# From chunk 1 on, weighted sums stay transposed and go by DRAM to channel order; POOL gates, divides and splits them; three attention starts move

### What does this kernel compute?

```python
# mLSTM attention, B=2, H=8, S=768, D=40, step by step over t
C = f_stab * C + i_stab * outer(v_t, k_t)
n = f_stab * n + i_stab * k_t
h_tilde = C @ q_t
denom = max(abs(n . q_t), 1.0)
y_t = sigmoid(o_gate_t) * h_tilde / denom
# two feed-forward layers over the 1536 tokens x 320 channels
x = y as (B*S, H*D)
x = ((x @ w_a) * (x @ w_b)) @ w_out       # w_a, w_b 320x1536
out = leaky(x @ w_in, 0.01) @ w_out2      # w_in 320x2048
```

### What was edited?

For chunk 0 nothing changes. From chunk 1 on (`FIRST_T`) the transposes and VectorE's gating are left out. The sync engine's queue takes the norm rows to one row for each head, stores the transposed sums to a DRAM scratch and loads them back with one channel on each partition (channels 0 to 255 as two halves of a 512-column block, the last 64 channels with one batch on each half of the partitions). VectorE takes the reciprocal of the norms, the queue stores them broadcast over the 40 channels of a head and loads them back in the same order. POOL multiplies by the output gate (which the host now lays out by channel), then by the reciprocals, and makes the high and low parts. Waits on y or x0 become waits on the copies of the transposed sums. `START` moves for chunk 1 from 13 to 12 and for chunk 3 from 35 to 33.

```diff
@@ -56,6 +56,13 @@
+FIRST_T = 1
+ROUND = 2 * B * L
+NEXT_GROUP = [first for first, _ in SPANS1]
@@ -84,7 +91,7 @@
 
 
 
-START = {1: 13, 2: 24, 3: 35, 4: 47, 5: 56}
+START = {1: 12, 2: 24, 3: 33, 4: 47, 5: 56}
 STEP_AT = (0, 1, 2, 3, 4, 5, 6, 8)
 
 GATES_PARTS_AT = (0, 2, 4)
@@ -129,6 +136,8 @@
 def build(nc, gates0_d, gates_row_d, gates_ch_d, qk_d, tok_d, o_d, w1_d, w2_d, out_d):
     a_scratch = nc.dram_tensor("a_scratch", (LATER, BH, L), F32, kind="Internal").ap()
     e_scratch = nc.dram_tensor("e_scratch", (LATER, BH, L), F32, kind="Internal").ap()
+    y_scratch = nc.dram_tensor("y_scratch", (NCH - FIRST_T, DM, B, L), F32, kind="Internal").ap()
+    r_scratch = nc.dram_tensor("r_scratch", (NCH - FIRST_T, DM, B, L), F32, kind="Internal").ap()
 
     ctx = ExitStack()
     with ctx:
@@ -234,6 +243,8 @@
         den = sb(att, "den", [P, H])
         den_neg = sb(att, "den_neg", [P, H])
         rden = sb(att, "rden", [P, H])
+        norm = sb(att, "norm_by_head", [P, L])
+        norm_neg = sb(att, "norm_negated", [P, L])
         att.close()
 
         gates0_in = sem("gates0_in")
@@ -439,6 +458,14 @@
             heads = slice(HU * j, HU * (j + 1))
             engine.dma_start(qk[half(b), 0, :, heads], qk_d[0, half(b), :, heads]).then_inc(qk0_in[j], 16)
 
+        def by_channel(buf):
+
+            return buf[:, 0:ROUND], [buf[half(b, HALF), ROUND:ROUND + L] for b in range(B)]
+
+        y_ch = x0[:].rearrange("p b d -> p (b d)")
+        r_ch = yt[:].rearrange("p b n -> p (b n)")[:, 0:B * DM]
+        o_ch = ogate[:].rearrange("p b h d -> p (b h d)")
+
         def load_v(engine, c):
             engine.dma_start(tok[:, BH * D:TOKW], tok_d[c, :, BH * D:TOKW]).then_inc(v_in, 16)
 
@@ -456,7 +483,7 @@
 
                 if p == 0:
                     sp.wait_ge(xs_ready, x0_parts(NCH))
-                    sp.wait_ge(x0_ready, 2 * NCH)
+                    sp.wait_ge(x0_ready, 2 * FIRST_T)
                 else:
                     sp.wait_ge(p2_done, TILES1 - NT1 + min((p * PAIRW - 1) // W1C + 1, NT1))
                 sp.dma_start(pair_f[p][:, 0:2 * AW].rearrange("p (k n) -> p k n", k=2)[:, :, 0:4 * P],
@@ -480,13 +507,13 @@
 
             def load_a(c):
                 if c >= 2:
-                    sp.wait_ge(y_ready, 2 * (c - 1))
+                    sp.wait_ge(yt_copied, 2 * (c - 1))
                 sp.dma_start(wexp[:, c % 2], a_scratch[c - 1:c].to_broadcast([P, BH, L])).then_inc(abc_in[c % 2], 16)
 
             def load_e(c):
 
 
-                sp.wait_ge(y_ready, 2 * c)
+                sp.wait_ge(yt_copied, 2 * c)
                 for b, rows in enumerate((HALF, D)):
                     sp.dma_start(qdec[half(b, rows)],
                                  e_scratch[c - 1:c, H * b:H * (b + 1)].to_broadcast([rows, H, L])).then_inc(eab_in, 16)
@@ -503,8 +530,44 @@
                     load_k(c)
 
             def load_o(c):
-                sp.wait_ge(x0_ready, 2 * c)
-                sp.dma_start(ogate[:], o_d[:, c]).then_inc(o_in, 16)
+                if c <= FIRST_T:
+                    sp.wait_ge(x0_ready, 2 * c)
+                else:
+                    sp.wait_ge(y_gated, c - FIRST_T)
+                sp.dma_start(o_ch, o_d[:, c]).then_inc(o_in, 16)
+
+            def load_by_channel(buf, src, done):
+                main, last = by_channel(buf)
+                sp.dma_start(main.rearrange("p (k n) -> p k n", k=2),
+                             src[0:2 * P].rearrange("(k p) b t -> p k (b t)", p=P)).then_inc(done, 16)
+                for b in range(B):
+                    sp.dma_start(last[b], src[2 * P:DM, b]).then_inc(done, 16)
+
+            def turn(c):
+
+                k = c - FIRST_T
+                sp.wait_ge(yt_copied, 2 * c + 2)
+                for b in range(B):
+                    for odd in range(2):
+                        row = HALF * odd + D
+                        sp.dma_start(norm[H * b + odd:H * (b + 1):2], yt[row:row + 1, b]).then_inc(norm_in, 16)
+                by_head = y_scratch[k].rearrange("(x o d) b t -> o b d x t", o=2, x=HU)
+                for b in range(B):
+                    for odd in range(2):
+                        sp.dma_start(by_head[odd, b], yt[half(odd), b].rearrange("p (x t) -> p x t",
+                                                                                 t=L)).then_inc(y_out_done, 16)
+                sp.wait_ge(y_out_done, 4 * 16 * (k + 1))
+                if k:
+                    sp.wait_ge(xs_ready, x0_parts(c))
+                load_by_channel(y_ch, y_scratch[k], y_in)
+                sp.wait_ge(den_done, 4 * B * FIRST_T + 3 * (k + 1))
+                sp.wait_ge(norm_in, 4 * 16 * (k + 1))
+                by_head = r_scratch[k].rearrange("(h d) b t -> b h d t", d=D)
+                for b in range(B):
+                    sp.dma_start(by_head[b], norm[H * b:H * (b + 1)].unsqueeze(1).to_broadcast([H, D, L])
+                                 ).then_inc(r_out, 16)
+                sp.wait_ge(r_out, 2 * 16 * (k + 1))
+                load_by_channel(r_ch, r_scratch[k], r_in)
 
 
             sp.dma_start(gates0[:], gates0_d).then_inc(gates0_in, 16)
@@ -548,10 +611,13 @@
                     sp.wait_ge(qdec_ready, c - 2)
                 load_qk(c)
                 load_e(c)
+                if c > FIRST_T:
+                    turn(c - 1)
                 load_o(c)
                 load_tok(c)
                 if c + 1 < NCH:
                     load_a(c + 1)
+            turn(NCH - 1)
             load_w2(0)
             load_ops(0)
             load_w2(1)
@@ -606,6 +672,39 @@
                                         ea_state[0:TWO, c - 1].unsqueeze(2).to_broadcast([TWO, H, DV]),
                                         ALU.mult).then_inc(sdec_ready, 1)
 
+            def gate_sums(c):
+                pool.wait_ge(y_in, 3 * 16 * (c - FIRST_T + 1))
+                pool.wait_ge(o_inverted, 2 * c)
+                nc.gpsimd.tensor_tensor(y_ch, y_ch, o_ch, ALU.mult).then_inc(y_gated, 1)
+
+            def x0_by_channel(c):
+                k = c - FIRST_T
+                pool.wait_ge(r_in, 3 * 16 * (k + 1))
+                pool.wait_ge(y_gated, k + 1)
+                nc.gpsimd.tensor_tensor(y_ch, y_ch, r_ch, ALU.mult).then_inc(y_divided, 1)
+                main, last = by_channel(y_ch)
+                main = main.rearrange("p (k t) -> p k t", t=CT)
+                cols = chunk_cols(c)
+                pool.wait_ge(y_divided, k + 1)
+                nc.gpsimd.tensor_scalar(xs[:, 0:2, cols], main, 1.0, 1.0, ALU.mult, ALU.mult).then_inc(xh_done, 1)
+
+                places = [(xs[half(b, HALF), 2, c * CT + b * L:c * CT + (b + 1) * L],
+                           xs[half(1 - b, HALF), 2, c * CT + b * L:c * CT + (b + 1) * L]) for b in range(B)]
+
+                pool.wait_ge(xh_done, x0_parts(c) + 1)
+                nc.gpsimd.tensor_scalar(places[0][0], last[0], 1.0, 1.0, ALU.mult, ALU.mult).then_inc(half_split, 1)
+                pool.wait_ge(half_split, 2 * k + 1)
+                nc.gpsimd.tensor_scalar(places[1][0], last[1], 1.0, 1.0, ALU.mult, ALU.mult).then_inc(xh_done, 1)
+                pool.wait_ge(xh_done, x0_parts(c) + 2)
+                nc.gpsimd.tensor_tensor(xs[:, 3:5, cols], main, xs[:, 0:2, cols].bitcast(F32),
+                                        ALU.subtract).then_inc(xs_ready, 1)
+                (high0, low0), (high1, low1) = places
+                pool.wait_ge(xs_ready, x0_parts(c) + 1)
+                nc.gpsimd.tensor_tensor(low0, last[0], high0.bitcast(F32), ALU.subtract).then_inc(half_split, 1)
+                pool.wait_ge(half_split, 2 * k + 2)
+                nc.gpsimd.tensor_tensor(low1, last[1], high1.bitcast(F32), ALU.subtract).then_inc(xs_ready, 1)
+                pool.wait_ge(xs_ready, x0_parts(c) + 2)
+
             def w1_low(j):
                 pool.wait_ge(w_high, j + 1)
                 nc.gpsimd.tensor_tensor(w1_part(j, 1, 0, W1L), w1_raw(j, W1L), w1_part(j, 0, 0, W1L).bitcast(F32),
@@ -684,12 +783,22 @@
                 w1_low(j)
             k_decayed(1)
             for c in range(2, NCH):
+                if c > FIRST_T:
+                    gate_sums(c - 1)
+
+                if c > FIRST_T and c in NEXT_GROUP:
+                    x0_by_channel(c - 1)
                 for n in range(4):
                     mask(c, n)
                 q_decayed(c)
                 if c < NCH - 1:
                     state_decayed(c)
+                if c > FIRST_T and c not in NEXT_GROUP:
+                    x0_by_channel(c - 1)
+                if c < NCH - 1:
                     k_decayed(c)
+            gate_sums(NCH - 1)
+            x0_by_channel(NCH - 1)
 
             prepare(("w", 0))
             prepare_out(0)
@@ -734,7 +843,9 @@
 
             def yt_copy(c, b):
                 act.wait_ge(yt_ready, 2 * c + b + 1)
-                if c:
+                if c > FIRST_T:
+                    act.wait_ge(y_divided, c - FIRST_T)
+                elif c:
```

(51 more changed lines are left out.)

### What did one profiled run look like?

How to read it: one execution, slowest core, us unless ns; L and a number is a source line. 1 busy time by engine, 2 the same in 40 slices (tenths; PEclk the granted TensorE clock), 3 DMA queues, 4 the chain that set the end, 5 groups by cost and what they waited for, 6 DMA issues and landing times.

```text
span 426.0 us, 8342 instructions
## 1 busy us (share of the span) xinstructions
PE 420.0 (99%) x3231; PEld 386.2 (91%) x3231; DVE 224.8 (53%) x427; ACT 195.2 (46%) x408; POOL 178.8 (42%) x139
## 2 busy tenths in 40 slices
PE   8899999999999999999999999999999999999997
PEld 6799999999888788888888889999999999999997
DVE  5653757567465364223245584765455444555443
ACT  5679474543635331223233335554353444544343
POOL 1898924150601300299458787798029300000000
PEclk9999999999999999999999999999999999999999
DMA  7999237262422100500152244000050000000001
GB/s 209 387 336 377 87 77 256 72 263 72 180 82 72 32 2 3 167 13 2 34 173 77 72 146 160 2 1 2 2 160 2 2 1 2 32 32 2 2 1 63
DMA packets 14249, 38.90 MB, mean 91 GB/s; under 512 B 1770, under 2 KB 3754, under 8 KB 12930
## 3 DMA queue, kind: packets, MB, share of 16 engines
q1 hardware_dynamic: 13598, 37.21, 25.3%
q10 hardware_dynamic: 612, 1.16, 1.1%
HBM read 33.13 MB, written 2.05 MB: 83 GB/s over the span
## 4 chain that ended last, share of the span: by engine, by line
PE 96%; DMA 1%; DVE 1%; ACTq 0%; ACT 0%; issue 0%; POOL 0%; DVEq 0%; POOLq 0%
PE banks L1352 32%; PE banks L1432 20%; PE banks L1385 19%; PE banks L1412 16%; PE banks L1222 3%; PE banks L1259 2%; DMA qk_buf<-qk 1%; PE banks L1248 1%; PE banks L1268 1%; PE banks L1234 1%; PE banks L1278 1%; ACTq L440 0%; ACT y_transposed L739 0%; DVE weights L936 0%; DVE x L975 0%
## 5 line engine op out<-in xcount | busy, mean ns | idle before, releaser
L1352 PE MATMUL banks<-x_parts,w_slots 128*128 128x256 f32 (+1 forms) x768 | 142.7, 339 | 0.2
L1352 PEld LDWEIGHTS banks<-x_parts,w_slots 128*128 128x128 f32 x768 | 119.0, 189 | 16.5 <-issue 0.6
L1385 PE MATMUL banks<-x_parts,w_parts 128*128 128x256 f32 x672 | 92.4, 283 | 0.0
L1385 PEld LDWEIGHTS banks<-x_parts,w_parts 128*128 128x128 f32 x672 | 87.6, 191 | 0.5 <-ACT m_copy L833 0.2
L1432 PE MATMUL banks<-w_parts,hidden_high 128*128 128x320 f32 x348 | 78.8, 310 | 0.0
L1068 DVE TENSOR_TENSOR banks<-banks,a_copy 128x256 f32<-128x256 f32 (+1 forms) x48 | 27.0, 563 | 76.8 <-PE banks L1352 67.4
L842 ACT ACTIVATE hidden_high<-banks 128x512 fp32r<-128x512 f32 x48 | 28.7, 598 | 80.5 <-DVE banks L1132 43.2
L1412 PE MATMUL banks<-hidden_high,w_slots 128*128 128x256 f32 (+1 forms) x240 | 64.3, 342 | 0.0
L1432 PEld LDWEIGHTS banks<-w_parts,hidden_high 128*128 128x128 f32 x348 | 57.0, 189 | 0.0
L1432 PE MATMUL banks<-w_parts,hidden_low 128*128 128x320 f32 x180 | 55.6, 309 | 0.0
L812 ACT ACTIVATE hidden_high<-banks 128x256 fp32r<-128x256 f32 (+1 forms) x48 | 23.5, 490 | 68.2 <-DVE banks L1068 66.5
(11 more groups left out here) (134 smaller groups left out, 484.6 us busy)
## 6 DMA issues: line engine op xcount, KB each, us to landing
w_raw<-w SPq DMA_DIRECT2D x12, 576.0 KB, 6.5
qk_buf<-qk SPq DMA_DIRECT2D x5, 1024.0 KB, 8.7
weights<-a_scratch SPq DMA_DIRECT2D x5, 1024.0 KB, 7.0
w_raw<-w SPq DMA_DIRECT2D x8, 512.0 KB, 3.8
w_raw<-w SPq DMA_DIRECT2D x7, 320.0 KB, 4.2
tok_buf<-tok SPq DMA_DIRECT2D x5, 336.0 KB, 2.9
tok_buf<-tok SPq DMA_DIRECT2D x5, 320.0 KB, 5.1
o_gate<-og SPq DMA_DIRECT2D x5, 320.0 KB, 2.9
```

What stands on the lines that cost most here:

```text
L1352: ins = nc.tensor.matmul(banks[:, bank, 0:t.size], w, xs[:, xi, t.cols], start=(n == 0), stop=(n == len(terms) - 1))
L1385: ins = nc.tensor.matmul(banks[:, bank, 0:CT], operand(pair_r[p], P, pa, a), operand(ops_r[g % 2], CT, pb, b), start=(first and k == 0), s ...
```

### How fast was the old version?

| | us |
|---|---|
| median of 3 runs | 428.07 (427.98 to 428.19) |
| the profiled execution, its time | 427.77 |
| the profiled execution, its span | 426.0 |
| PE busy | 420.0 (99%) |
| DVE busy | 224.8 (53%) |
| ACT busy | 195.2 (46%) |
| POOL busy | 178.8 (42%) |
| mean DMA rate | 91 GB/s |
| chain that ended last, share of PE | 96% |

### What was expected?

The prediction took TensorE, busy 99% of the span, to bound the kernel: 428.1 - 6.5 (transposes) + 8.5 (tile 12) + 4 (tile 24) + 1.5 (gating before masks) = 435.6, rounded down to 435 us, range 426 to 443.

### What happened to the run time?

Run time went up by 7.7%.

The changed kernel takes 460.76 us (median of 3 runs, 459.98 to 463.17) against 428.07 us: a ratio of 1.077, 95% interval 1.072 to 1.082. The profiled execution took 463.17 us, its span 461.4 us; that is 2.4 us above the median, so single times in its trace can lie up to about that much late.

The account below looks back on a forecast made before the run.

Parts of the forecast that it names:

- 6.5 us leave TensorE with the transposes: Between two tiles' first products on TensorE: removing y and x0 transposes saves 1.29 us for each of five chunks, 6.5 us.
- The path takes about 18 us, and tile 12 waits 8.5 us: Chunk 1's x0 path from sums copied at 48.3 us to split at 66.5; TensorE waits about 8.5 us at tile 12.
- One place earlier brings chunk 1's sums to 48.3 us: Chunk 1's transposed sums, copied at 49.2 us before, come at 48.3, as one output projection, about 0.9 us, is saved.
- Tile 24 waits 4 us, and chunk 2's gating in front of the masks costs 1.5 us: Tile 24: same path against five tiles, about 4 us; POOL's gating before chunk 3's masks and queued VectorE projection work, about 1.5.
- Layer 2 has slack: Layer-2 preparation: starts later but has slack, so no time was added for it.

### Why was the prediction right in direction and missed in size?

The main cause of the measured +32.7 us: x0, the input of the first layer, comes for chunk 1 and for chunks 2 and 3 over a serial path of small transfers. It takes 27 us in the profiled execution (25 us in two other runs) from the sums, copied transposed by ScalarE, to x0 split in its high and low parts, more than the tiles in front cover. Tile 12 is the first to need chunk 1 and tile 24 the first to need chunks 2 and 3. TensorE, before busy for 99% of the span, stands still there. With all transfers left out and POOL's work kept, the kernel took 422.5 us against 427.8 us before and 460.8 us with them. Between the profiled executions with and without the transfers lie 32.9 us of idle TensorE, where the prediction counted 14 (8.5, 4 and 1.5), and 8.8 us of longer products, where it counted nothing.

- *6.5 us leave TensorE with the transposes.* Near: in the run without transfers the kernel took 5.3 us less than before, and the profiled span was 6.3 us shorter.
- *The path takes about 18 us, and tile 12 waits 8.5 us.* This is the first step that failed, by size. The path took 27 us and tile 12 waited 15.8 us, then 1.1 us more for the low parts. Of the 9 us missed, 4.8 lie in the landing of the broadcast store of the reciprocals: it had been given the 2.3 us of a store of 320 KB from 128 partitions, and took 7.1 us after its last issue, from 8 partitions. With that store made from 40 partitions' rows the stretch from its first issue to the next load's fell from 8.6 to 3.55 us and the kernel to 446.7 us; with different rows of the same 8 partitions it stayed at 7.7 us (458.1 us). Issuing cost most of the rest: the eight transfers of the norm and of the sums, with the two loads ahead of them, held the queue 6.8 us where 4.25 were counted, and the next five 3.2 us instead of 2.0. Of this, 1.2 us are one load whose issue took 1.76 us in this execution, where the median of ten such loads is 0.51. The store of the sums landed in 1.5 us, 0.8 sooner than counted.
- *One place earlier brings chunk 1's sums to 48.3 us.* Not in the profiled execution: 49.80 us, against 49.19 before, with ScalarE waiting there 0.8 us for the decay sums and 1.2 us for the next weights, and TensorE 0.8 us for VectorE's products in front of the second scores. Counted from the first product of the first layer, the sums came after 31.9 us in both. In the five other traces with the earlier place they came after 30.9 to 32.0 us. So the place brought between nothing and 1 us, and with the starts of attention put back where they were before the kernel took the same time (461.7 us).
- *Tile 24 waits 4 us, and chunk 2's gating in front of the masks costs 1.5 us.* The mechanisms were right and the sizes too low: 6.3 us and 4.3 us, and a third wait of 1.5 us for the v load behind the transfers on the same queue was not counted. These are one chain: putting the starts back turned the mask wait into a v wait of 4.0 us, at 461.7 us in all.
- *The clock.* The prediction gave it no term, and this is the second step that failed. The granted clock fell to half in the waits and stayed there for over 5 us of work after the wait at tile 12, and again at tile 24. The same 3161 products took 8.8 us more than in the run without transfers (421.4 against 412.6 us busy). At tile 24, with TensorE busy throughout, the next tile started 9.28 us later instead of 5.89, so up to 3.4 us of the time are lost to the low clock there. What it costs of the time in all is not shown: keeping TensorE busy during the waits with 152 extra products did not bring it back (460.2 us), as the clock fell just behind them.
- *Layer 2 has slack.* Right: TensorE waits for nothing there. From tile 24 to the end it takes 317.0 us, against 315.3 before and 312.7 in the run without transfers, and 3.4 of these 4.3 us lie in tile 24, the longer products at half clock.

The range reached only 8 us above the forecast. It had no room for a landing that takes three times its price in each of the three paths before tile 24, and none for the clock. The direction was right for its reason: the path is longer than the tiles that cover it.

### What carries over to other kernels?

Where one engine is busy 99% of the time, taking 5 to 6 us of work from it by a detour pays only if the detour is covered: count the detour link by link, and compare it with the work between its start and its use before anything else. Half of this detour (the sums' round trip) already cost more than the gain: 429.8 us against 427.8 before. A store from few partitions is a link to price by itself, and a queue or an engine that must stand and wait for such a path (POOL at the gating, the sync engine's queue at the store) holds back all that is behind it, here the masks and the v load of the next chunk.

### What was not expected of the hardware?

- The same 320 KB in rows of 512 bytes to DRAM: 1.75 us from last issue to landing from 40 partitions (four stores), 7.1 us from 8 (two stores) with one row read 40 times, 6.2 us from 8 with different rows.
- Issuing is not one price: 0.40 us for a store of the sums, 0.65 us for a norm row, 0.73 us for a broadcast store. A broadcast load of q_decayed mostly takes 0.51 us, but one of ten took 1.76.
- A clock held at full through 13.7 us of extra products still fell to half 4 us later, behind a stretch with 1.5 us of work in it.
- 16 products with 512 columns took 7.32 us where the granted clock was 0.50 until their last 0.7 us, and 3.92 us where it was 1.00.
